# Attention values: two split fp32r products stacked against one plain fp32 product on two column groups

**Profile.** One profiled execution on the slowest core, in us unless ns is written; L12 is line 12 of the kernel. 1 busy time (PEld: TensorE's weight loads), 2 busy tenths in 40 slices (PEclk: granted clock), 3 DMA queues, 4 the chain that ended last, 5 costly groups with the idle time before them and its releaser, 6 DMA issues.

```text
span 705.8 us, 10209 instructions
## 1 busy us (share of the span) xinstructions
PE 694.2 (98%) x3810; PEld 607.6 (86%) x3810; DVE 375.7 (53%) x710; ACT 309.5 (44%) x634; POOL 254.7 (36%) x280
## 2 busy tenths in 40 slices
PE   8899999999999999999999999999999999999998
PEld 7699889899999999888888888888888899988876
DVE  4898988979888856953113211131111489933410
ACT  4777777777778851311111111121111377743411
POOL 6756896696499132388600000000050070000000
PEclk7899999999999999999999999999999999999999
DMA  5453424434245021143200000010050520000011
GB/s 170 132 134 103 122 78 130 136 81 114 63 130 162 19 66 33 31 120 107 72 1 0 1 1 0 1 60 1 1 178 1 159 80 1 1 31 30 31 46 45
DMA packets 25921, 47.11 MB, mean 67 GB/s; under 512 B 3728, under 2 KB 10768, under 8 KB 25616
## 3 DMA queue, kind: packets, MB, share of 16 engines
q1 hardware_dynamic: 23392, 38.11, 19.2%
q0 software_dynamic: 2336, 7.95, 3.5%
q10 hardware_dynamic: 144, 0.39, 0.2%
HBM read 36.02 MB, written 3.15 MB: 55 GB/s over the span
## 4 chain that ended last, share of the span: by engine, by line
PE 92%; DVE 6%; ACT 1%; issue 1%; POOL 0%; DVEq 0%; ACTq 0%; POOLq 0%
PE ps L1590 19%; PE ps L1556 19%; PE ps L1352 10%; PE ps L1338 10%; PE ps L1638 9%; PE ps L1652 9%; PE ps L1327 5%; PE ps L1328 5%; PE ps L1362 3%; PE ps L1433 2%; PE ps L1282 1%; PE ps L1403 1%; PE ps L1488 1%; DVE pt_l L919 1%; PE ps L1575 1%
## 5 line engine op out<-in xcount | busy, mean ns | idle before, releaser
L1160 DVE SCALAR_TENSOR_TENSOR hid_l<-ps,hid_h 128x512 fp32r<-128x512 f32 x48 | 33.2, 692 | 197.1 <-ACT hid_h L806 197.1
L806 ACT ACTIVATE hid_h<-ps 128x512 fp32r<-128x512 f32 x48 | 28.8, 599 | 223.6 <-PE ps L1556 223.6
L919 DVE TENSOR_TENSOR pt_l<-ps,pt_h 128x384 fp32r<-128x384 f32 x192 | 106.0, 552 | 36.3 <-ACT pt_h L708 35.9
L708 ACT ACTIVATE pt_h<-ps 128x384 fp32r<-128x384 f32 x192 | 94.6, 494 | 37.0 <-PE ps L1338 36.8
L1338 PE MATMUL ps<-cst,prob 128*128 128x128 f32 x576 | 97.3, 278 | 2.3 <-DVE pt_l L919 1.2
L912 DVE TENSOR_REDUCE row_min<-ps 128x1 f32<-128x768 f32 x96 | 91.2, 950 | 2.3 <-PE ps L1328 2.3
L1338 PEld LDWEIGHTS ps<-cst,prob 128*128 128x128 f32 x576 | 69.3, 142 | 21.9 <-issue 14.3
L697 ACT ACTIVATE prob<-ps,row_min 128x768 f32<-128x768 f32 x96 | 86.5, 901 | 2.4 <-DVE row_min L912 2.4
L1590 PE MATMUL ps<-w_h,hid_h 128*128 128x512 f32 x192 | 76.2, 397 | 0.0
L1590 PE MATMUL ps<-w_h,hid_l 128*128 128x512 f32 x192 | 75.5, 393 | 0.0
L1590 PE MATMUL ps<-w_l,hid_h 128*128 128x512 f32 x192 | 74.7, 389 | 0.0
(11 more groups left out here) (179 smaller groups left out, 1515.0 us busy)
## 6 DMA issues: line engine op xcount, KB each, us to landing
w_raw<-in_moe_w_ch SPq DMA_DIRECT2D x24, 256.0 KB, 2.5
raw_d<-in_q SPq DMA_DIRECT2D x8, 384.0 KB, 3.3
raw_v<-in_v SPq DMA_DIRECT2D x16, 192.0 KB, 2.5
out<-out_s SPq DMA_DIRECT2D x12, 256.0 KB, 2.0
raw_qk<-in_k SPq DMA_DIRECT2D x15, 192.0 KB, 3.3
raw_qk<-in_q SPq DMA_DIRECT2D x15, 192.0 KB, 3.2
q<-q SPq DMA_DIRECT2D x15, 192.0 KB, 3.9
k<-k SPq DMA_DIRECT2D x15, 192.0 KB, 3.4
```

The source lines that it names most:

```text
L708: nc.scalar.activation(pt_h[a][:, R * hf:R * hf + R, (t % R) * P:(t % R + 1) * P], ps[:, 4 + hf, 0:HALF].rearrange("p (j c) -> p j c", j=R ...
L919: nc.vector.tensor_tensor(pt_l[a][part], ps[:, 4 + hf, 0:HALF].rearrange("p (j c) -> p j c", j=R), as_f32(pt_h[a][part]), ALU.subtract).th ...
```

**Old kernel.**

| what | value |
|---|---|
| median of 3 runs | 707.22 us (707.11 to 707.36) |
| profiled execution, time | 707.65 us |
| profiled execution, span | 705.8 us |
| TensorE busy, whole span | 694.2 us (98%) |
| VectorE, ScalarE, Pool busy | 375.7, 309.5, 254.7 us |
| value products L1352, busy, 192 on `pt_h` and 192 on `pt_l` | 69.9 and 64.7 us |
| turning products of the result, L1362, 192 records | 25.0 us |
| probability transposes L1338, 576 records | 97.3 us |
| idle before the weight loads of L1338 from 30 to 270 us, ended by issue | 13.7 us, 42 times |
| chain that ended last, TensorE's share | 92% |

**Task.**

```python
def _attn_ref(q, k, v, centroids):        # q, k, v: (2, 8, 768, 64) float32
    ...
    mask = q_assign[:, :, :, None] == k_assign[:, :, None, :]
    scores = scale * np.matmul(q, k.transpose(0, 1, 3, 2))
    scores = np.where(mask, scores, -1000000000.0)
    scores = scores - np.max(scores, axis=-1, keepdims=True)
    attn = np.exp(scores)
    attn = attn / (np.sum(attn, axis=-1, keepdims=True) + 1e-09)
    return np.matmul(attn, v).astype(np.float32)
```

**Patch.** The turned probabilities are stored once, as plain fp32, the left half by ScalarE and the right half by VectorE, in double-buffered tiles. v is used as loaded, in three buffers. Per half head there are six fp32 products with 64 weight columns; even ones write partitions 0 to 63, odd ones 64 to 127 of the bank. The result is turned by three 128x128 transposes; VectorE adds the two halves in a reduction into x, and Pool later multiplies x by the inverse row sums, before it folds a block. TensorE computes the scores first and then turns both halves. Pool's fold blocks move to heads 5, 7, 9, 11, 13 and 14. The diff, cut to its core:

```diff
@@ -46,8 +46,10 @@
 SUM_EPS = 1e-9
 SCALE = float(D) ** -0.5
 AHEAD = 1
+V_BUFS = 3
 W1_AHEAD = 2
 ROW_LAG = 2
+FOLD_AT = (5, 7, 9, 11, 13, 14)
 RAW_OUT = 4
 
 
             k2[s] = sb(att, f"k2_{s}", [S], F32R)
-            v_n[s] = sb(att, f"v_n{s}", [NT, 2, D], F32R)
             if s == 0:
                 mask_n = sb(att, "mask_n", [R, 2, 2 * 2, C])
                 mask_r = [sb(att, f"mask_r{j}", [R, P], F32R) for j in range(4)]
         prob = [sb(att, f"prob{s}", [NT, P]) for s in range(2)]
-        pt_h = [sb(att, f"pt_h{a}", [NT, HALF], F32R) for a in range(2)]
-        pt_l = [sb(att, f"pt_l{a}", [NT, HALF], F32R) for a in range(2)]
+        pt = [[sb(att, f"pt{par}{a}", [NT, HALF]) for a in range(2)] for par in range(2)]
+        v_n = [sb(att, f"v_n{j}", [NT, D]) for j in range(V_BUFS)]
         o_s = sb(att, "o_s", [HALF])
         row_min = sb(att, "row_min", [2 * NT])
         row_sum = sb(att, "row_sum", [2 * NT, 2])
         den = sb(att, "den", [2, R])
-        rden = sb(att, "rden", [2, R])
+        rden = sb(att, "rden", [NH, 2, R])
         dot_max = sb(att, "dot_max", [4 * NT])
@@ -394,8 +393,11 @@
                 sp.dma_start(raw_qk[D:2 * D, :], k_t[s, i, :, :]).then_inc(k_loaded, 16)
 
             def load_v(i, s):
-                sp.dma_start(raw_v[:, :].rearrange("p (a r d) -> p a r d", a=2, r=R),
-                             token_view(v, s, i)).then_inc(v_loaded, 16)
+                n = 2 * i + s
+                if n >= V_BUFS:
+                    sp.wait_ge(o_ready, AHEAD + 2 * (n - V_BUFS) + 2)
+                sp.dma_start(v_n[n % V_BUFS][:, :, :].rearrange("p (a r) d -> p a r d", a=2),
+                             token_view(v, s, i)).then_inc(v_loaded[n % V_BUFS], 16)
 
             def serve(i, s, loads=True):
 
@@ -517,15 +517,6 @@
                 low(k1[s][0:D, :], raw_qk[D:P, :], as_f32(k1[s][D:P, :])).then_inc(k_split, 1)
                 pool.wait_ge(k_split, n + 1)
 
-            def split_v(n, s):
-                pool.wait_ge(v_loaded, 16 * n + 16)
-                if n >= 2:
-                    pool.wait_ge(o_ready, AHEAD + 2 * n - 2)
-                raw = raw_v[:, :].rearrange("p (n d) -> p n d", d=D)
-                high(v_n[s][:, :, 0, :], raw).then_inc(v_high, 1)
-                pool.wait_ge(v_high, n + 1)
-                low(v_n[s][:, :, 1, :], raw, as_f32(v_n[s][:, :, 0, :])).then_inc(v_split, 1)
-
             def split_w1(f):
 
                 pool.wait_ge(w1_raw_loaded[f % 2], 16 * (f // 2 + 1))
@@ -543,7 +534,14 @@
                 near, far = x[:, b, :, at:at + wide], x[:, b, :, DM - at:DM - at - wide:-1]
                 total, diff = both[:, 0, :, 0:wide], both[:, 1, :, 0:wide]
                 block = quad[:, :, 0:wide]
+                pool.wait_ge(rden_done, 2 * (step + 2) + 2)
                 pool.wait_ge(x_stored, AHEAD + 2 * (step + 2) + 2)
+                for i in (2 * j, 2 * j + 1):
+                    own = x[:, b, :, BLOCKS[i] * D:(BLOCKS[i] + 1) * D]
+                    by_row = rden[:, 2 * i + b, :, :].rearrange("p a r -> p (a r)")
+                    nc.gpsimd.tensor_tensor(own, own, by_row.unsqueeze(2).broadcast_to([P, NT, D]),
+                                            ALU.mult).then_inc(x_scaled, 1)
+                pool.wait_ge(x_scaled, 2 * fold_order(b, j) + 2)
                 nc.gpsimd.tensor_tensor(total, near, far, ALU.add).then_inc(both_done, 1)
                 nc.gpsimd.tensor_tensor(diff, near, far, ALU.subtract).then_inc(both_done, 1)
                 pool.wait_ge(both_done, 2 * fold_order(b, j) + 2)
@@ -593,7 +591,6 @@
             pool.wait_ge(k2_first, 1)
             low(k1[0][0:D, :], raw_d[1][0:D, :], as_f32(k2[0][0:D, :])).then_inc(k_split, 1)
             pool.wait_ge(k_split, 1)
-            split_v(0, 0)
             scale_q(1)
 
             for n in range(1, NH):
@@ -604,15 +601,15 @@
                                             first_src.unsqueeze(1).broadcast_to([P, 4 * NT, C]),
                                             ALU.mult).then_inc(hit_w_done, 1)
                     split_w1(0)
-                if n >= 5 and (n - 5) % 4 < 2:
-                    fold_block((n - 5) % 4, (n - 5) // 4)
-                    if n in (9, 10):
-                        fold_edges(n - 9)
+                if n in FOLD_AT:
+                    step = FOLD_AT.index(n)
+                    fold_block(step % 2, step // 2)
+                    if step in (2, 3):
+                        fold_edges(step - 2)
                 if n < NH - 1:
                     scale_q(n + 1)
                 if n < W1_EARLY:
                     split_w1(n)
-                split_v(n, n % 2)
                 if n in (12, 13):
                     if n == 12:
                         pool.wait_ge(dots_ready, UNITS_M)
@@ -699,16 +696,16 @@
                                      bias=row_min[:, col:col + 1], scale=-1.0,
                                      accum_out=row_sum[:, col, 0:1]).then_inc(exp_ready, 1)
 
-            def store_high(n, t, hf):
+            def store_left(n, t):
 
                 g, a = 6 * n + t, t // R
-                act.wait_ge(turn_ready, 2 * g + hf + 1)
-                if t % R == 0 and hf == 0 and n:
-                    act.wait_ge(o_ready, AHEAD + 2 * n + a - 1)
+                act.wait_ge(turn_ready, 2 * g + 1)
+                if t % R == 0 and n >= 2:
+                    act.wait_ge(o_ready, AHEAD + 2 * (n - 2) + a + 1)
                 nc.scalar.activation(
-                    pt_h[a][:, R * hf:R * hf + R, (t % R) * P:(t % R + 1) * P],
-                    ps[:, 4 + hf, 0:HALF].rearrange("p (j c) -> p j c", j=R),
-                    ACT.Copy).then_inc(high_ready, 1)
+                    pt[n % 2][a][:, 0:R, (t % R) * P:(t % R + 1) * P],
+                    ps[:, 4, 0:HALF].rearrange("p (j c) -> p j c", j=R),
+                    ACT.Copy).then_inc(left_stored, 1)
 
             def store_o(n, a):
                 act.wait_ge(o_ready, AHEAD + 2 * n + a + 1)
@@ -717,12 +714,11 @@
                 nc.scalar.activation(o_s[:, :], ps[:, o_bank(n, a), 0:HALF], ACT.Copy).then_inc(o_stored, 1)
 
             def step(n, s, t, more=True):
-                store_high(n, t, 0)
                 if t < 5:
                     exponent(n, s, t + 1)
                 elif more:
                     exponent(n + 1, 1 - s, 0)
-                store_high(n, t, 1)
+                store_left(n, t)
 
 
@@ -912,14 +908,13 @@
                 nc.vector.tensor_reduce(row_min[:, col:col + 1], ps[:, 2 * (t % 2):2 * (t % 2) + 2, 0:HALF],
                                         axis=AX.XY, op=ALU.min).then_inc(min_ready, 1)
 
-            def store_low(n, t, hf):
+            def store_right(n, t):
                 g, a = 6 * n + t, t // R
-                dve.wait_ge(high_ready, 2 * g + hf + 1)
-                part = (slice(None), slice(R * hf, R * hf + R), slice((t % R) * P, (t % R + 1) * P))
-                nc.vector.tensor_tensor(pt_l[a][part], ps[:, 4 + hf, 0:HALF].rearrange("p (j c) -> p j c", j=R),
-                                        as_f32(pt_h[a][part]), ALU.subtract).then_inc(low_ready, 1)
-
-
+                dve.wait_ge(turn_ready, 2 * g + 2)
+                if t % R == 0 and n >= 2:
+                    dve.wait_ge(o_ready, AHEAD + 2 * (n - 2) + a + 1)
+                nc.vector.tensor_copy(pt[n % 2][a][:, R:2 * R, (t % R) * P:(t % R + 1) * P],
+                                      ps[:, 5, 0:HALF].rearrange("p (j c) -> p j c", j=R)).then_inc(right_stored, 1)
 
             def first_masks(j):
 
@@ -987,25 +982,22 @@
 
             def invert(n, a):
                 dve.wait_ge(den_done, 2 * n + a + 1)
-                nc.vector.reciprocal(rden[:, a, :], den[:, a, :]).then_inc(rden_done, 1)
+                nc.vector.reciprocal(rden[:, n, a, :], den[:, a, :]).then_inc(rden_done, 1)
 
             def store_x(n, s, a, i):
-                dve.wait_ge(rden_done, 2 * n + a + 1)
                 dve.wait_ge(fold_ready, AHEAD + 2 * n + a + 1)
                 at = BLOCKS[i] * D
-                nc.vector.tensor_tensor(x[:, s, R * a:R * a + R, at:at + D],
-                                        ps[:, o_bank(n, a), 0:R * D].rearrange("p (r d) -> p r d", r=R),
-                                        rden[:, a, :].unsqueeze(2).broadcast_to([P, R, D]),
-                                        ALU.mult).then_inc(x_stored, 1)
+                nc.vector.tensor_reduce(x[:, s, R * a:R * a + R, at:at + D],
+                                        ps[:, o_bank(n, a), 0:HALF].rearrange("p (r e d) -> p r d e", r=R, e=2),
+                                        axis=AX.X, op=ALU.add).then_inc(x_stored, 1)
 
             def step(n, s, t, more=True):
 
-                store_low(n, t, 0)
                 if t < 4:
                     minimum(n, s, t + 2)
                 elif more:
                     minimum(n + 1, 1 - s, t - 4)
-                store_low(n, t, 1)
+                store_right(n, t)
 
```

(57 more changed lines are left out.)

**Effect.** Faster: a run takes 0.78% less time than it did.

| kernel | median | lowest to highest | runs |
|---|---|---|---|
| before | 707.36 us | 707.11 to 709.67 us | 5 |
| changed | 702.42 us | 701.35 to 703.7 us | 5 |

The ratio is 0.9922, with a 95% interval of 0.9902 to 0.9942. The profiled spans are 705.8 us before and 701.5 us after.

A forecast was written before the change was run, and what follows sets the result against it. The prediction took TensorE to bound the attention and summed 707.2 - 12 (turning the result) - 4 (steps) + 3 = 694 us; it predicted 694.5 us, range 685 to 705.

The forecast's parts named there:

- TensorE bounds the attention: In the attention, TensorE was taken as the limit, busy 23.86 of 24 us, so its time was counted start to start.
- Turning the result: Per half head, three transposes at 0.30 to 0.35 us replace 0.70 us, saving 0.37 us 32 times: -12 us.
- Value products: Six fp32 products per half head: 2.2 us, up to 2.5, against 2.26 before; -2 to +7 us over 32 half heads.
- The forecast rival: Value products of two groups do not overlap: 3.84 us a half head, 742 us total; any slowdown over 0.2% had chance 0.12.
- Steps: Scores first: one switch fewer, no wait for VectorE's low part; 4 us taken back of 13.7 us idle before transposes.
- The switch: In the value products, 0.14 us of switching per part, within 1.42 + 0.78 = 2.2 us a half head.
- The FFT stage absorbs Pool's later folds: After the attention: Pool's last blocks come about 2 us later, and the FFT stage was expected to absorb it.

**Why the prediction was right in its direction and wrong in its size.**

The change makes the kernel 4.9 us faster (702.42 against 707.36 us, ratio 0.9922); 12.7 us were forecast. The main cause of the measured outcome: the change takes 11.4 us from the turning of the result and frees TensorE of about 9 us of small waits for the other engines, but pays some 18 us for its transposes of the probabilities. Each of the 64 parts with value products now costs 0.26 us more in the transposes ahead of it: TensorE goes from them to column groups, to fp32 products and not fp32r ones, and turns six tiles in a row instead of twice three. Going to the column groups and back is the dearest piece, and most of its price lies in the products and the scores behind them: with the same number of streamed columns over the full array, and half of the products left out, the kernel took 684.6 us, 17.8 us less.

- **TensorE bounds the attention.** Only half right. It was busy 23.86 of 24 us, but from start to start its instructions held about 9 us of waits, for ScalarE's exponential and for the store of the high part by ScalarE and then of the low part by VectorE. With lighter stores alone (the low part left out) and the same work on TensorE the kernel took 701.4 us, 5.3 us less than its before.
- **Turning the result: -12 us.** Right in the complete change: 20.1 us became 8.7 us, -11.4, and with the old turning put back the changed kernel took 711.6 us, 9.1 more. But it is not a saving of its own. Made alone in the kernel before, it cost 4.8 us (712.2 us): the next transposes still started 0.64 us after the turning in the median, because they waited for the exponential, and the products of every second half head waited for VectorE's store into x, which grew from 0.34 to 0.55 us (6 us in all). In the complete change hardly a wait of either kind is left: the turning before scores takes 0.25 us and the transposes before products 0.75 us every time.
- **Value products: -2 to +7 us, a wash.** Right: 70.8 us became 69.2 us. The two column groups overlap, as the four assignment dots had shown; the parts take 1.44 and 0.80 us, 2.24 together, where 2.2 were estimated. The forecast rival, that they would not overlap, was wrong for this order of products, though real for another: with three products of a group in a row the kernel took 743.8 us.
- **Steps: -4 us. This is the step that failed.** It was argued as one switch fewer, and some of the 13.7 us saved for which TensorE's weight loads sat idle before the transposes. That idle time did go, down to 0.9 us, but it was no measure of TensorE's time. The waits saved were about 9 us, more than the forecast took, but the transposes of the probabilities went from 50.7 to 64.3 us and the scores only from 74.3 to 70.5 us: +9.8 us, 13.8 us from the forecast. What the forecast put at nothing is a dearer set of transposes. Three and three with scores between took 0.24 + 0.25 us before products at best; six in a row take 0.75. Of the 0.26 us more, 0.10 us goes when the fp32 products use the full array (0.65 us), another 0.08 us when they are fp32r products (0.57 us), and 0.08 us stay, for six transposes in a row; before the turning of the result six in a row cost 0.09 us more as well (0.65 against 0.24 + 0.32). At 64 steps with products and 32 with a turning that is 64 times 0.26 and 32 times 0.09, 19.5 us, or about 18 when the dearer transposes behind a turning or the dots in the kernel before are counted (0.05 us each, 1.6 us). About 3.5 us of waits inside the transposes' intervals went: 14.4 us, where the sum of the intervals says 13.6. That the entry is dear by itself is seen with the old order of the step put back in the changed kernel: three transposes before value products took 0.42 us there, not 0.24 (the whole kernel 709.1 us).
- **The switch was priced at 0.14 us a part.** It was read from the row of the dots, which shows the way out alone. Comparing the changed kernel with the full-width run gives 0.35 us for the way in and out together. A part of it fell to the transposes' interval and a part to that of the scores behind the products, so that the products' own interval looked as forecast. That this term came out right is in part luck: the form was right, but only a part of the price showed in it.
- **The FFT stage absorbs Pool's later folds.** Nothing in the result speaks against it: of the profiled difference of 4.3 us, 3.8 us lie between the first and the last turning and 0.5 us ahead of the first, and what follows the last takes 440.9 us before and 440.8 us after.

So one term was of the wrong sign, and the waits that the forecast saw only in part made good for some of it.

What stays open: how the 0.35 us of a round trip split between the way in and the way out. The 0.10 us in front of the products are the way in; the 0.25 us in the products and the scores behind them hold the way out, and perhaps more. They are not the second group's trailing: two products on one group alone paid them too (2.24 us through the scores, against 2.01 at full width). Nor was it tried whether the lighter stores alone leave other waits under a still lighter TensorE: with them alone 5.3 us went, where the intervals had shown about 9.

**What to carry to other kernels.**

Price a change of the array's tiling by both its ends, and count how many times a schedule makes it: here 0.35 us each, and halving their number, with all six products of a half head in one stretch, brought the kernel to 696.8 us. The place counts too: the same stretch one step later took 705.4 us, because the transposes then waited for the exponential. Where an engine is busy 99% of a stretch, compare its intervals from start to start with the shortest of their kind before calling it the bound; a cut in its work may only uncover a wait, as the shorter turning of the result did when made alone (712.2 us against 707.4). Parts of a change that each cost 4 to 5 us alone can win together, as the turning and the rest of the change did here (712.2 and 711.6 us alone, 702.4 together), so test them together before dropping one.

**What the runs showed of the hardware.**

- Six fp32 products with 64 weight columns, alternating between two column groups, stream as three: 2.09 us for six of 384 columns in one stretch. In the order three and three they stream as five (2.08 + 1.44 us in two parts, against 1.44 + 0.80 alternating).
- Going from transposes or fp32r products over the full array to such products and back costs about 0.35 us, 0.10 us of it visible in front of the products and 0.25 us in the products and the scores behind them. Two such products on one group alone cost the same (2.24 us through the scores, against 2.01 over the full array).
- Six 128x128 fp32 transposes in a row take 0.57 us up to an fp32r product and 0.65 us up to a further transpose; two groups of three with fp32r products of 384 columns between them take 0.24 + 0.25 and 0.24 + 0.32 us.
- TensorE's busy time in the profile was 23.86 of 24 us in a kernel that waited for about 9 us in 222: the modelled ends of its matmuls reach over short waits.
